# Two feed-forward layers behind linear attention: unrolled, with token blocks of 256 to 512, intermediate activations in DRAM and full-row scores

**Profile.** One profiled execution on the slowest core, in us unless ns is written; L12 is line 12 of the kernel. 1 busy time (PEld: TensorE's weight loads), 2 busy tenths in 40 slices (PEclk: granted clock), 3 DMA queues, 4 the chain that ended last, 5 costly groups with the idle time before them and its releaser, 6 DMA issues.

```text
span 1127.9 us, 17409 instructions
## 1 busy us (share of the span) xinstructions
PE 1110.7 (98%) x6604; PEld 1062.5 (94%) x6604; DVE 449.5 (40%) x1017; ACT 307.8 (27%) x651; POOL 227.5 (20%) x226
## 2 busy tenths in 40 slices
PE   8999999999999999999999999999999999999997
PEld 7889899999899998999999999999999999999997
DVE  4655455554555554555543332222222222222221
ACT  2124322222222222222222443222222222222222
POOL 4545622222222222222210462010101010101000
PEclk7579999999999999999999999999999999999999
DMA  7204211111111111111101240000000000000000
GB/s 158 71 22 120 70 22 22 22 22 23 23 23 35 30 22 24 22 22 22 22 1 43 78 129 5 1 22 1 22 1 22 3 19 5 16 9 12 14 8 24
DMA packets 101701, 34.69 MB, mean 31 GB/s; under 512 B 76657, under 2 KB 101618, under 8 KB 101618
## 3 DMA queue, kind: packets, MB, share of 16 engines
q1 hardware_dynamic: 101618, 33.57, 12.0%
HBM read 28.84 MB, written 4.72 MB: 30 GB/s over the span
## 4 chain that ended last, share of the span: by engine, by line
PE 96%; DVE 2%; issue 1%; ACT 0%; DMA 0%; POOL 0%; SPq 0%; DVEq 0%; ACTq 0%
PE up L974 55%; PE acc L1017 26%; PE ps_t L923 3%; PE ps_y L952 3%; PE ps_y L955 1%; PE ps_y L948 1%; PE ps_t L911 1%; PE ps_t L912 1%; PE up L1041 1%; PE acc L952 1%; PE up L955 1%; DVE y L731 1%; PE ps_t L965 1%; PE up L923 0%; DVE x_lo L737 0%
## 5 line engine op out<-in xcount | busy, mean ns | idle before, releaser
L974 PE MATMUL up<-x_hi,w_hi 128*128 128x384 f32 x1152 | 402.9, 350 | 0.7 <-DVE x_lo L737 0.7
L974 PE MATMUL up<-x_lo,w_hi 128*128 128x384 f32 x1152 | 387.4, 336 | 0.0
L974 PE MATMUL up<-x_hi,w_lo 128*128 128x384 f32 x1152 | 387.1, 336 | 0.0
L751 DVE TENSOR_TENSOR hid<-up,hid 128x384 f32<-128x384 f32 x192 | 107.1, 558 | 353.9 <-PE up L974 353.9
L974 PEld LDWEIGHTS up<-x_hi,w_hi 128*128 128x128 f32 x1152 | 216.8, 188 | 11.0 <-DVE x_lo L737 1.1
L974 PEld LDWEIGHTS up<-x_lo,w_hi 128*128 128x128 f32 x1152 | 217.4, 189 | 0.0
L974 PEld LDWEIGHTS up<-x_hi,w_lo 128*128 128x128 f32 x1152 | 217.0, 188 | 0.0
L545 ACT CAST h_hi<-hid 128x384 fp32r<-128x384 f32 x192 | 98.8, 514 | 384.6 <-DVE hid L751 384.6
L539 ACT ACTIVATE hid<-up 128x384 f32<-128x384 f32 x192 | 94.6, 493 | 261.9 <-PE up L974 261.9
L756 DVE TENSOR_TENSOR h_lo<-hid,h_hi 128x384 fp32r<-128x384 f32 x192 | 122.5, 638 | 73.3 <-ACT h_hi L545 71.5
L1017 PE MATMUL acc<-h_hi,w_hi 128*128 128x384 f32 x288 | 103.4, 359 | 0.0
(11 more groups left out here) (141 smaller groups left out, 1269.1 us busy)
## 6 DMA issues: line engine op xcount, KB each, us to landing
raw<-in_r SPq DMA_DIRECT2D x22, 192.0 KB, 2.8
raw<-in_k SPq DMA_DIRECT2D x22, 192.0 KB, 3.4
raw<-in_v SPq DMA_DIRECT2D x22, 192.0 KB, 3.6
out<-raw SPq DMA_DIRECT2D x7, 576.0 KB, 3.0
y<-in_moe_w_gate SPq DMA_DIRECT2D x12, 192.0 KB, 2.7
y<-in_moe_w_val SPq DMA_DIRECT2D x12, 192.0 KB, 3.1
y<-in_moe_w_out SPq DMA_DIRECT2D x12, 192.0 KB, 3.4
raw<-in_moe_w_gate SPq DMA_DIRECT2D x12, 192.0 KB, 2.6
```

The costliest lines, as they stand in the source:

```text
L751: dve.tensor_tensor(hid[:, n % 2, :], up[(2 * n + 1) % 3][:, 0:TB], hid[:, n % 2, :], ALU.mult).then_inc(hid_done, 1)
L974: last = pe.matmul(out_ap, lhs, rhs, start=(done == 0), stop=(done == total - 1))
```

**Old kernel.**

- time, median of 3 executions: 1111.69 us
- lowest and highest: 1111.34, 1127.48 us
- profiled execution, span: 1127.9 us
- TensorE matmul busy: 1110.7 us, 98% of the span, 6604 instructions
- TensorE weight load busy: 1062.5 us, 94%
- VectorE busy: 449.5 us, 40%
- ScalarE busy: 307.8 us, 27%
- GpSimd busy: 227.5 us, 20%
- DMA: 34.69 MB, mean 31 GB/s
- chain that ended last: PE 96%, DVE 2%, issue 1%

**Reference program.**

```python
B, H, S, D = 4, 8, 768, 48          # attention: state of 48x48 per batch and head
for t in range(S):
    cur = einsum('bhd,bhe->bhde', u * k[t], v[t])
    y[t] = einsum('bhd,bhde->bhe', r[t], state + cur)
    state = w * state + einsum('bhd,bhe->bhde', k[t], v[t])
x = y as 3072 tokens x 384
xn = x / sqrt(mean(x*x) + 1e-6) * rms_g           # layer 1, d_ff = 1536
x = (silu(xn @ w_gate) * (xn @ w_val)) @ w_out
out = (sigmoid(x @ w2_gate) * (x @ w2_val)) @ w2_out   # layer 2, same sizes
```

**Modification.** All loops are unrolled. Layer 1 takes token blocks of 256, 384, 384 and four times 512, layer 2 takes blocks of 512 (its down product has four banks of 384 columns). The layer begins after unit 10, and later units are spread over its first six blocks: turn, scores and outputs stand at three consecutive places of which each step has three. k is turned into two tiles, each zero in the rows of the other head, and scores multiply all 128 rows; three copies of ScalarE instead of one read a turned unit, and one VectorE operation masks both heads. Layer 1 has one bank for gate and one for value products, layer 2 two of each. y1 is stored to DRAM and loaded again. Weights are staged in three buffers, and layer 1's odd slices are split by VectorE, the even ones by GpSimd. While units run alone, two matmuls of 256 columns (fillers) stand beside each from the third on, where one of 96 columns stood before.

```diff
-TB = 384
-UNIT_LEAD = NF + 3
+FILLERS = 2
+BLOCKS = (256, 384, 384, 512, 512, 512, 512)
+FIRST = tuple(sum(BLOCKS[:j]) for j in range(len(BLOCKS) + 1))
+NB1 = len(BLOCKS)
+TB = 512
+NB2 = B * S // TB
+CB2 = TB // P
+LEAD = 10
+RING = 3
...
+        y1 = nc.dram_tensor("y1", (P, KC, B * S), f32, kind="Internal").ap()
-        y1 = sb("y1", [P, KC, B * S])
...
+        gate_bank2, value_bank2 = (ps_g, ps_x), (ps_v, ps_t)
+        acc2 = [*acc, ps_y]
...
+        begins = {}
+        for j in range(NB1 - 1):
+            first = LEAD if j == 0 else FIRST[j + 1] // P * PAIRS
+            last = FIRST[j + 2] // P * PAIRS
+            for n, a in enumerate(range(first, last)):
+                begins[3 * NF * j + n * 32 // (last - first)] = a
+        def turns_at(at):
+            return begins.get(at)
+        def scores_at(at):
+            return begins.get(at - 1)
+        def outputs_at(at):
+            return begins.get(at - 2)
...
-                act.copy(kr_of(i, a), turn_bank(i, a)[:, 0:2 * P]).then_inc(turned_read, 1)
+                for e in range(2):
+                    rows = slice(e * HP, (e + 1) * HP)
+                    act.copy(kT[rows, a % RING, e, :], src[rows, 0:P])
+                act.copy(rT[:, a % RING, :], src[:, P:2 * P]).then_inc(turned_read, 1)
...
-                for e in range(2):
-                    last = dve.tensor_tensor(scoreT[:, s, e, :], scores_of(i, a, e), mask, ALU.mult)
-                last.then_inc(masked, 1)
+                dve.tensor_tensor(scoreT[:, a % 2, :, :], unit_bank(a)[:, 2 * P:4 * P].rearrange("p (e t) -> p e t", e=2),
+                                  mask.unsqueeze(1).broadcast_to([P, 2, P]), ALU.mult).then_inc(masked, 1)
...
                 for e in range(2):
-                    rows = slice(e * HP, (e + 1) * HP)
-                    last = pe.matmul(scores_of(i, a, e), kr[rows, 0:P], kr[rows, P:2 * P],
+                    last = pe.matmul(unit_bank(a)[:, (2 + e) * P:(3 + e) * P], kT[:, a % RING, e, :], rT[:, a % RING, :],
                                      start=True, stop=True, skip_group_check=True)
...
-                if early(i, a):
-                    warm_up(1, increment_of(i, a)[:, 0:2 * D], ident, ident[:, 0:2 * D])
...
+                if n == 0:
+                    pe.wait_ge(masked, LEAD)
+                elif n <= N1:
+                    pe.wait_ge(silu_done, n)
+                elif n > N1 + 1:
+                    pe.wait_ge(sig_done, n - 1)
+                bank = ps_g if n < N1 else gate_bank2[n % 2]
+                exact(bank[:, 0:tokens(n)], inputs(n, 0)).then_inc(gate_done, 1)
...
+            def beside(at):
+                if outputs_at(at) is not None:
+                    outputs(outputs_at(at))
+                if input_at(at) is not None:
+                    turn_input(input_at(at))
+                if turns_at(at) is not None:
+                    turn(turns_at(at))
+                if scores_at(at) is not None:
+                    scores(scores_at(at))
...
-            for q in range(UNIT_LEAD + 2):
+            for q in range(LEAD + 2):
                 if q == 1:
-                    scores(0, 0)
-                if q < UNIT_LEAD:
-                    turn(0, q)
-                if 2 <= q <= UNIT_LEAD:
-                    scores(0, q - 1)
+                    pe.wait_ge(fac_k, len(FIRST_HEADS))
+                    scores(0)
+                if q < LEAD:
+                    turn(q)
+                if 2 <= q <= LEAD:
+                    scores(q - 1)
+                warm_up(FILLERS if q >= 2 else 0, (ps_y if q <= 8 else acc[1])[:, 0:2 * P], ident, cst[:, :])
...
+            for n in range(N1):
+                beside(3 * n)
+                gate(n)
+                beside(3 * n + 1)
+                value(n)
+                beside(3 * n + 2)
+                if n >= 1:
+                    down(n - 1)
+            for n in range(N1, NSTEPS):
+                gate(n)
+                value(n)
+                down(n - 1)
+            down(NSTEPS - 1)
```

**Effect.** Change in run time: +2.2%.

The changed kernel takes 1135.62 us (median, 1134.86 to 1136.10), the kernel before 1111.34 to 1127.58 us. The ratio is 1.0224, 95% interval [1.0207, 1.0242]: slower by 2.2%. Executions of the kernel before lie mostly near 1111 or near 1128 us, a few near 1122; this ratio compares with the first group, the ratios given further down with bases that take in slower executions too, and its profiled execution belongs to the second group, while the changed kernel has one group only.

A forecast was written before the change was run, and what follows sets the result against it. TensorE was taken to bound the kernel; from 1111.7 us, matmul overhead -7, score drains -17, added units +8, shared gaps and new stalls together 0, and lead -4 gave about 1092 us, range 1076 to 1109.

The forecast's parts named there:

- the one on the first block of layer 1: Layer 1's short 256-token block, with weight splits beside it, may stall for a few us, as the first steps did before.
- shared gaps: In layer 1, outputs and the next turn now often share a gap, worth a little; with new stalls together 0.
- The term for the scores: Layer 1 attention units: full-row operands remove a drain around half-row score matmuls, about 0.2 us a unit, 86 units, -17 us.
- the term for added units: Five more attention units ride in layer 1, about 1.6 us each, +8 us.
- The term for wider matmuls: Blocks of 512 make 756 fewer layer matmuls; 10 us saved if overhead is per instruction, nothing if per column; taken as -7.
- The start of the layer: Ahead of layer 1, ten units with fillers replace 15 old ones; at full clock it starts perhaps 4 us earlier, -4.
- The slower case that was named: TensorE waits 1 us per step in the first two blocks (+24), fillers fail to hold the clock (+20): about 1136 us; slower 0.05.

**Why the prediction was wrong.**

The forecast was 1092 us, a gain; measured were 1135.6 against 1111.4 us. The first step that failed is the one on the first block of layer 1.

**Main cause: the new order of work in the first block starves TensorE.** In the kernel before GpSimd subtracted the low parts of all weight slices, and TensorE waited for none of them; in the changed kernel VectorE has the odd slices. The forecast allowed a few us of stalls for the block of 256 tokens and set them off against shared gaps, "together 0". The block took 94.6 us. Its matmuls, prorated from 56.2 us for 384 columns, are 37.4 us, and ten units at the old 1.9 us are 19 us: an excess of some 38 us. VectorE subtracted the low part of each odd weight slice in the very step whose gate product needed it, and behind the hidden low part of the step before, which hangs on the value product just done. TensorE had only nine 256-column down matmuls to cover this (1.1 us at full clock), and waited 16.0 us in five places. In all it stood idle for 26.5 us of the block. After four of these five waits some or all of the gate product ran at half clock (after the one of 2.9 us it did not), and the granted clock of the block was 0.84. With this subtraction moved one slice ahead, and nothing else, the kernel took 1115.8 us and the block 75.0 us. With the normalising and the turning of each chunk moved a third of a step later too, it took 1099.5 us and the block 66.4 us. So two places in the order of work cost 36.1 us, more than the whole loss of 24.2 us. What holds the block 10 us above the 56.4 us of its matmuls and units stays open; 3.4 us of it are a wait for a subtraction of GpSimd.

**Second cause: the normalised chunk.** From a chunk's sum, its mean square (ScalarE), its root (GpSimd) and its normalising (VectorE) run in a chain, and TensorE's turning waits at a fixed place for it: 13.0 us in ten places of the changed kernel, 14.5 us in ten with the subtraction one slice ahead, and 2.3 us in three with normalising and turning later as well. That edit took 16.3 us off the kernel (1115.8 to 1099.5). The forecast didn't price this chain. In the kernel before TensorE has no such wait; that its longer steps left the chain more room is an argument, not a test.

**GpSimd holding up VectorE is a part, and a small one.** The subtraction of GpSimd took 2.64 us, and a VectorE operation of 0.26 us that began 0.02 us after it took 2.68 us. With all those subtractions of the block on VectorE, one slice ahead, the block became a further 3.0 us shorter and the kernel 4.4 us (1111.4). This also ended a 3.4 us wait of TensorE for one of them. The Trainium skill, SBUF — State Buffer, Who interferes with whom, says that GpSimd and certain VectorE instructions share a port pair as an exclusive lock: "Whoever issues first gets the shared pair for the whole instruction". The 2.68 us beside 2.64 us agree with it.

**The term for the scores was near.** Forecast were 0.2 us a unit, 17 us. Put alone into the kernel before, full-row scores gave 1098.6 against 1111.8 us (the mean of its two faster executions beside them), 13.2 us for 81 units, and 0.16 us a unit in a middle block. Where the time lay was half right: the 0.10 us ahead of the scores vanished and the scores themselves became 0.06 us shorter, but the first layer matmul behind them still takes 0.26 us instead of 0.28, so that most of this cost isn't the half rows'. The Trainium skill, TensorEngine Tiling (Array Packing), Key Properties, states that a change of tiling mode drains TensorE; the vanished gap on entry agrees, the one on exit doesn't show it. In the changed kernel units of the later blocks cost (459.6 - 332.5) / 76 = 1.67 us (five blocks take 459.6 us together, blocks of their widths without units 332.5), where they cost 1.90 us in the kernel before. So the term for added units was a little small too: five more at 1.6 us were to cost 8 us, at 1.9 us they cost 9.5.

**The term for wider matmuls came out in size.** The forecast left open whether the 0.013 us above streaming belongs to the instruction or grows with the columns. At full clock layer matmuls start 0.119 us apart at 256 columns, 0.173 at 384 and 0.227 at 512; less columns / 2.4 GHz (0.107, 0.160, 0.213) that leaves 0.012, 0.013 and 0.013 us. So it belongs to the instruction. The last block of layer 1 shows the saving: 73.4 us, where four thirds of the old block are 74.9 us, 1.5 us for each of the four blocks of 512. In layer 2 the down products kept 384 columns, and 432 fewer matmuls at 0.013 us should have saved some 6 us (an estimate); measured was 1.0 us of 449, because gate matmuls took 0.231 us there and nine of the twelve down matmuls of a step 0.177. Why those are slower is open. Together this is about the 7 us forecast, though by another split.

**The start of the layer.** The forecast had it 4 us earlier than in the faster executions of the kernel before. The changed kernel's first gate was at 50.5 us, and the old one's was at 64.7 us in an execution of 1128 us at half clock; no trace of an execution near 1111 us was taken, so its start is an estimate, 64.7 less 16 to 18.4 us (the distance of the two groups' times, and that of the spans 1127.9 and 1109.5), 46 to 49 us. By it the start was not earlier but 2 to 4 us later. The forecast gave ten units with their fillers 2.4 us each; from 12 to 50.5 us they took 38.5 us, 6.0 of them one wait for GpSimd's decayed k, and the granted clock was 0.82. With half-row scores replaced the old kernel's profiled execution kept a full clock there and started the layer at 46.6 us, and none of its four executions came near 1128 us. That the clock of this stretch makes the groups of the old kernel's times fits all of this, and also the mean granted clock of whole executions (0.994 to 0.998 from 1108 to 1112 us, 0.982 near 1122, 0.973 to 0.975 from 1127 to 1130); no trace of the faster group shows the stretch itself. The two fillers beside each unit are no gain: without them the layer starts 6.3 us earlier, and one execution took 4 us less.

**The sum closes.** Against the faster group: start +2 to +4, first block +38 (less 2 that the old one lost too), five more units in the layer 5 x 1.9 = +9.5, 76 units 0.23 us cheaper -18, wider matmuls -7: about +23 to +25, and +24.2 were measured.

**The slower case that was named hit the time, and only in part the mechanism.** It gave 1136 us a small chance, from TensorE waiting 1 us in each step of the first two blocks on single banks and weight splitting (+24), and a half clock ahead of the layer (+20). Weight splitting did it, but in five waits of 1.7 to 5.2 us for VectorE's part and one of 3.4 us for GpSimd's, all in the first block; no wait for a gate or value bank stands in the trace, and the second block took 77.0 us. The part ahead of the layer cost 2 to 4 us. So the agreement of its total with 1135.6 us is luck.

**What to carry to other kernels.**

When the steps of a pipeline are made shorter, the work that hides behind them isn't: list what each engine does in order within one short step, and ask which operation a matmul needs in the same step in which it is made. Weight preparation belongs at least one slice ahead of its use, and a chain over three engines needs places further apart when steps shrink. A change of many parts should be priced part by part: full-row scores alone brought the kernel before to 1098.6 us, as much as all parts together with both orders mended (1099.5).

**What was not expected of the hardware.**

In the profiled execution of the old kernel TensorE was busy for 52.1 of 53 us with the small float32 matmuls of its units and yet had a granted clock of 0.50; part of that busy share is the half clock itself, at which matmuls take up to twice as long (nine of 256 columns 1.9 us against 1.1, in the changed kernel). With the two 64-row score matmuls of a unit made 128-row ones it was 1.00 through the same units. This is one trace of each, and the mean clock of the old kernel's faster executions (0.994 to 0.998) says that half rows don't hold the clock down every time. In the changed kernel, where TensorE waited often, the clock went between the two levels many times in 100 us. After the waits of 5.2 and 3.8 us nine 256-column matmuls started over 1.9 us instead of 1.1 us, after one of 2.9 us they ran at full clock. What a layer matmul takes beyond its columns at full clock was 0.012 to 0.013 us at 256, 384 and 512 columns, with the gate products of layer 2 (0.231 us at 512) as an exception that stays open.
